# Projections and layer-norm transposes in two PSUM banks each behind the attention; x split one tile earlier; last output blocks finished one by one

**Profiler page.** One profiled execution on the slowest core, in us unless ns is written; L12 is line 12 of the kernel. 1 busy time (PEld: TensorE's weight loads), 2 busy tenths in 40 slices (PEclk: granted clock), 3 DMA queues, 4 the chain that ended last, 5 costly groups with the idle time before them and its releaser, 6 DMA issues.

```text
span 856.2 us, 13611 instructions
## 1 busy us (share of the span) xinstructions
PE 815.8 (95%) x4804; PEld 738.0 (86%) x4804; DVE 435.4 (51%) x1060; ACT 403.6 (47%) x889; POOL 331.8 (39%) x436
## 2 busy tenths in 40 slices
PE   7779799999999999999989999999999999999997
PEld 7657689898999989888879999999999999999996
DVE  6777787678777787765532222322322222332222
ACT  5867866677766767652322433322222223222222
POOL 5977886588666886622833520000000000000000
PEclk9998899999999999999999999999999999999999
DMA  7765543344434434304111301000000001000000
GB/s 263 219 190 157 144 132 120 107 134 135 136 103 112 138 100 133 108 1 148 37 63 32 117 1 38 1 1 37 1 1 38 1 1 38 1 0 37 1 1 37
DMA packets 42130, 65.52 MB, mean 77 GB/s; under 512 B 4880, under 2 KB 23824, under 8 KB 42064
## 3 DMA queue, kind: packets, MB, share of 16 engines
q1 hardware_dynamic: 42064, 64.66, 24.9%
HBM read 59.85 MB, written 4.79 MB: 75 GB/s over the span
## 4 chain that ended last, share of the span: by engine, by line
PE 84%; ACT 5%; DVE 4%; POOL 3%; issue 3%; DMA 1%; SPq 0%; ACTq 0%; DVEq 0%; POOLq 0%
PE psum L964 11%; PE psum L935 10%; PE psum L986 8%; PE psum L984 8%; PE psum L985 8%; PE psum L1002 8%; PE psum L1003 8%; PE psum L1001 8%; PE psum L902 5%; PE psum L869 4%; PE psum L852 2%; PE psum L853 2%; PE psum L948 2%; ACT prob L1305 2%; ACT p_hi L1328 1%
## 5 line engine op out<-in xcount | busy, mean ns | idle before, releaser
L1259 DVE SCALAR_TENSOR_TENSOR act<-act,psum 128x384 f32<-128x384 f32 x96 | 53.2, 554 | 288.2 <-ACT act L1418 288.2
L1418 ACT ACTIVATE act<-psum,three 128x384 f32<-128x384 f32 x96 | 55.9, 582 | 287.2 <-PE psum L986 287.2
L984 PE MATMUL psum<-x_hi,w_hi 128*128 128x384 f32 x384 | 129.9, 338 | 1.6 <-DVE x_lo L1212 1.6
L986 PE MATMUL psum<-x_hi,w_lo 128*128 128x384 f32 x384 | 130.1, 339 | 0.0
L985 PE MATMUL psum<-x_lo,w_hi 128*128 128x384 f32 x384 | 129.5, 337 | 0.0
L1003 PE MATMUL psum<-w_hi,g_lo 128*128 128x512 f32 x288 | 113.9, 395 | 0.0
L1002 PE MATMUL psum<-w_lo,g_hi 128*128 128x512 f32 x288 | 113.7, 395 | 0.0
L1001 PE MATMUL psum<-w_hi,g_hi 128*128 128x512 f32 x288 | 112.0, 389 | 0.0
L1328 ACT ACTIVATE p_hi<-psum 128x384 fp32r<-128x384 f32 (+1 forms) x120 | 58.5, 502 | 79.2 <-PE psum L869 46.5
L1305 ACT ACTIVATE prob<-prob,nmax 128x128 f32<-128x128 f32 (+4 forms) x144 | 83.5, 581 | 21.6 <-DVE nmax L1103 20.8
L1121 DVE TENSOR_TENSOR p_lo<-psum,p_hi 128x384 fp32r<-128x384 f32 (+1 forms) x120 | 67.2, 571 | 40.3 <-ACT p_hi L1328 40.0
(11 more groups left out here) (110 smaller groups left out, 1843.9 us busy)
## 6 DMA issues: line engine op xcount, KB each, us to landing
qk_raw<-qk SPq DMA_DIRECT2D x32, 480.0 KB, 3.5
bias<-cum_dram SPq DMA_DIRECT2D x88, 128.0 KB, 3.5
qk_raw<-qk SPq DMA_DIRECT2D x24, 256.0 KB, 2.6
v_raw<-v_rows SPq DMA_DIRECT2D x32, 160.0 KB, 2.7
bias_tail<-cum_dram SPq DMA_DIRECT2D x32, 144.0 KB, 3.9
out<-out_sb SPq DMA_DIRECT2D x6, 768.0 KB, 3.6
w_raw<-w_in SPq DMA_DIRECT2D x16, 256.0 KB, 3.3
w_raw<-w_out SPq DMA_DIRECT2D x16, 256.0 KB, 3.9
```

Of the source, the lines that this page charges most:

```text
L984: pe.matmul(ps, w2_hi[f][:, cols], xh, start=(c_ == 0), stop=False)
L986: last = pe.matmul(ps, w2_lo[f][:, cols], xh, start=False, stop=(c_ == NC - 1))
```

**Timings so far.**

| what | value |
|---|---|
| time, median of 3 runs | 859.82 us (858.64 to 860.19) |
| profiled execution, its span | 856.2 us |
| TensorE busy | 815.8 us, 95% of the span |
| VectorE, ScalarE, GpSimd busy | 435.4, 403.6, 331.8 us |
| chain that ended last | PE 84%, ACT 5%, DVE 4%, POOL 3%, issue 3%, DMA 1% |
| PE waits for DVE xT (L1208), whole span | 2.4 us in 4 waits |
| PE waits for ACT prob (L1305), whole span | 12.0 us in 16 waits |

**Task.**

```python
attn = softmax(scale * q @ k.T + min(-(cum[i] - cum[j]), 0), causal)   # cum: running sum of max(s, 0)
x = (attn @ v)                       # 4 batches, 8 heads, 576 rows, 64 wide -> x: 2304 x 512
h = x @ moe_w_in                     # 512 -> 1024
solu = h * softmax(h)
ln = (solu - mean) / sqrt(var + 1e-6) * moe_g_ln
x = ln @ moe_w_out                   # 1024 -> 512
h = x @ moe2_w_in                    # 512 -> 2048
g = h * clip(h + 3, 0, 6) / 6
out = g @ moe2_w_out                 # 2048 -> 512
```

**Patch.** From slot 15 (`ALONE`) on, where no attention is left, projections alternate between banks 3 (`T_BANK`) and 2, and the second half of the layer-norm transposes goes to bank 4 (`O_BANK`); the waits follow the banks. In steps 1 and 2 of every slot, the piece of the hidden product now comes ahead of the transposes. The first group's x is split in the slots of tile 16 in place of those of tile 17. In the last group, the last two chunks are run block by block, and each block is copied and stored by itself.

```diff
+ALONE = min(t for t in range(NT) if STARTS[t] > ITEMS + 2)
...
-            return O_BANK if t == NT - 1 and part == 1 else L_BANK
+            return O_BANK if t + 1 >= ALONE and part == 1 else L_BANK
+
+        def away(q):
+
+            return q // 2 + 2 >= ALONE and q < NPJ - NC
+
+        def projected(q):
+
+            return bank((T_BANK, 2)[q % 2] if away(q) else L_BANK, PJW)
...
-            for g in range(NG):
+            for g in range(NG - 1):
...
-            sp.wait_ge(out_stored, 16 * NG)
+            sp.wait_ge(last_copied_act, 1)
+            sp.dma_start(out_g[NG - 1][:, 0, :], out_sb[:, 0, :]).then_inc(out_stored, 16)
+            sp.wait_ge(last_copied_dve, 1)
+            sp.dma_start(out_g[NG - 1][:, 1, :], out_sb[:, 1, :]).then_inc(out_stored, 16)
+            sp.wait_ge(last_copied_act, 2)
+            sp.dma_start(out_g[NG - 1][:, 2, :], out_sb[:, 2, :]).then_inc(out_stored, 16)
+            sp.wait_ge(out_stored, 16 * (NG + 2))
...
-                    wait(pe, x2_done, 2 * (t - 1))
-                wait(pe, lnT_lo_done, 2 * t + part)
+                    wait(pe, x2_done, min(2 * (t - 1), 2 * (ALONE - 2)))
+                if ln_bank(t, part) == O_BANK:
+                    pe.wait_ge(x_done, UNITS)
+                    pe.wait_ge(lnT_lo_done, 2 * t)
+                elif t >= ALONE:
+                    pe.wait_ge(lnT_lo_done, 2 * (t - 1) + 1)
+                else:
+                    wait(pe, lnT_lo_done, 2 * t + part)
...
-                    pe.wait_ge(lnT_lo_done, max(4 * (g + 1), min(2 * (q // 2 + 2), 2 * NT)))
-                    wait(pe, x2_done, q)
+                    if away(q):
+                        pe.wait_ge(lnT_lo_done, 4 * (g + 1))
+                        probs_copied(ITEMS)
+                        pe.wait_ge(x2_done, q - 1)
+                    else:
+                        pe.wait_ge(lnT_lo_done, max(4 * (g + 1), min(2 * (q // 2 + 2), 2 * NT)))
+                        wait(pe, x2_done, q)
...
-                    last = pe.matmul(bank(L_BANK, PJW), w, x, start=(n == 0), stop=(n == 23))
+                    last = pe.matmul(projected(q), w, x, start=(n == 0), stop=(n == 23))
...
+                if j == 2:
+                    pe.wait_ge(x2_done, NPJ - NC)
...
+            def last_outputs():
+
+                for k in range(GT):
+                    rows = slice(k * P, (k + 1) * P)
+                    for f in range(NF2 - 2, NF2):
+                        if k == 0:
+                            pe.wait_ge(g_lo_done, NF2 * (NG - 1) + f + 1)
+                        gh, gl = g_hi[f % 2][:, rows], g_lo[f % 2][:, rows]
+                        pe.matmul(bank(4 + k), gh, w2_hi[f][:, NC * P:], start=False, stop=False)
+                        pe.matmul(bank(4 + k), gh, w2_lo[f][:, NC * P:], start=False, stop=False)
+                        last = pe.matmul(bank(4 + k), gl, w2_hi[f][:, NC * P:], start=False, stop=(f == NF2 - 1))
+                    last.then_inc(out_last, 1)
...
+                if r in (0, 1, 2):
+                    hidden(t, H_PARTS[r][0], H_PARTS[r][1])
                 if r in (1, 2) and t >= 1:
                     transpose_ln(t - 1, r - 1)
-                if r in (0, 1, 2):
-                    hidden(t, H_PARTS[r][0], H_PARTS[r][1])
...
-            for f in range(NF2 - 2, NF2):
-                output(NF2 * (NG - 1) + f, NG - 1, f)
+            last_outputs()
...
-                dve.tensor_copy(xT[:, d, PJW * g:PJW * (g + 1)], bank(L_BANK, PJW)).then_inc(x2_done, 1)
+                dve.tensor_copy(xT[:, d, PJW * g:PJW * (g + 1)], projected(q)).then_inc(x2_done, 1)
...
-                if t == NT - 1 and r in (1, 2, 4, 5):
+                if t == NT - 2 and r in (1, 2, 4, 5):
                     split_x2(0, (1, 2, 4, 5).index(r))
...
-            copy_out(NG - 1)
+            dve.wait_ge(out_stored, 16 * (NG - 1))
+            dve.wait_ge(out_last, 2)
+            dve.tensor_copy(out_sb[:, 1, :], bank(5)).then_inc(last_copied_dve, 1)
...
-                if t == NT - 1 and r in (1, 2, 4, 5):
+                if t == NT - 2 and r in (1, 2, 4, 5):
                     split_x2(0, (1, 2, 4, 5).index(r))
...
-            copy_out(NG - 1)
+            sc.wait_ge(out_stored, 16 * (NG - 1))
+            sc.wait_ge(out_last, 1)
+            sc.activation(out_sb[:, 0, :], bank(4), ACT.Copy).then_inc(last_copied_act, 1)
+            sc.wait_ge(out_last, 3)
+            sc.activation(out_sb[:, 2, :], bank(6), ACT.Copy).then_inc(last_copied_act, 1)
```

More of the change, by code:

```diff
@@ L514, in build @@
         out_done = sem("out_done")
+        out_last = sem("out_last")
+        last_copied_act = sem("last_copied_act")
+        last_copied_dve = sem("last_copied_dve")
         out_copied_act = sem("out_copied_act")
```

**Predicted.** TensorE, busy for 95% of the span, was taken to set the time. Gains of 6.7 us behind the attention and 0.8 at the end, less 1.1 for stalls, left 6.4 us: 853.4 us, range 850.3 to 858.0.

**Outcome.** Change in run time: -0.6%.

| | before | after |
|---|---|---|
| time, median of 10 executions each | 859.23 us | 855.19 us |
| all times | 857.28 to 861.31 | 853.35 to 856.52 |
| profiled span | 856.2 us | 851.5 us |

The ratio is 0.994, with a 95% interval of 0.9927 to 0.9953: faster by 4.0 to 6.3 us. The medians differ by 4.0 us, which is the small end of this interval, the profiled spans by 4.7 us.

The account below looks back on a forecast made before the run.

Parts of the forecast that it names:

- Waits that were to disappear: Behind the attention, TensorE's waits go: one projection bank 1.8 us, last low part of x 1.6, last tile's transpose bank 1.9.
- The clock: Between 431 and 445 us, the granted clock stays at 1.00 instead of 0.88, bringing back about 1.4 us.
- The end: Last group: one copy instead of two, last store 1.0 us shorter, less a TensorE wait for g_lo; net 0.8 us.
- What it costs: Slots 16 and 17: two stalls, 1.1 us, from x's splits ahead of tile 16's softmax and norm and later transposes.
- The rival of a slower kernel: Every slot: ScalarE waits for transposes 0.9 us later; half a microsecond in each of 17, ending at 862 us; slower 0.06.

**Why the prediction was right in its direction and too large in its gain.**

The forecast was 853.4 us, a gain of 6.4 us on 859.8; measured were 855.2 beside 859.2, a gain of 4.0 us by the medians (4.0 to 6.3 by the interval) and 4.7 us by the profiled executions. The time lies inside the range of 850.3 to 858.0.

**Main cause of the gain.** TensorE no longer waits for the last low part of the first group's x (x_lo) ahead of the second MLP. With the split of x put back into tile 17's slots, and all else as in the change, the kernel took 860.7 us beside 859.7 for the kernel before: the gain was gone. TensorE then waited 4.6 us for x_lo, and the granted clock was 0.50 behind it. In the stretch behind the attention the moved split is worth 4.3 us (119.49 us without it, 115.21 with it); banks and order without it gave 0.35 us there (119.84 before). The new banks alone gave 859.47 us beside 859.7, the new order alone made it 863.78. The new order isn't needed for the gain: with the old one, and banks, split and end as changed, the kernel took 855.46 us. The moved split alone, on the kernel before, was not run, so how much it gives without the banks is open.

**Waits that were to disappear, 5.3 us (1.8 + 1.6 + 1.9).** Right: all are gone from the trace. Each of the three gaps between two projections, where TensorE waited for the one bank, shrank from 0.89 to 0.12 us from matmul to matmul, 2.3 us in all for the 1.8 of the forecast. But the gaps don't gain by themselves. With the new banks alone, two of the three came back as waits of 0.6 us at the transposes for es (the tile behind softmax and norm), since TensorE then reached them before VectorE was done, and the wait for x_lo rose from 1.6 to 3.7 us.

**The clock, 1.4 us.** Right: before, the granted clock was 0.60 between 440 and 443 us, behind waits of 1.6 and 1.9 us, and the twelve matmuls of a hidden chunk there took 3.3 us against 2.1. After, the clock is 1.00 from 431 to 445 us.

**The end, 0.8 us net.** Right in kind in all three terms: one copy less (0.5 us), a stall for g_lo of the last chunk (a wait of 0.57 us, forecast 0.7; the last matmul came 0.88 us later in all), and the smaller store, which ended 2.9 us after its issue in place of 4.5 (1.5 to 1.6 us less, where 1.0 was expected from the time of a load of 256 KB). Net 1.15 us in the two traces, and 0.94 us as a mean over five kernels with the new end and three with the old.

**What it costs, 1.1 us for two stalls.** This is the term that was mis-sized. The forecast put one stall each in slots 16 and 17, since the moved split lies ahead of tile 16's softmax and norm on VectorE and the transposes come later. The stalls were put in the right slots but measured 0.5 us in slot 16 and 1.5 us in slot 17, and a third of 1.0 us, for lnT_lo ahead of the last projections, was not foreseen: 3.0 us. What was missed is a collision. VectorE's subtraction of two operands in SBUF was held up while a GpSimd copy or subtraction of 128x512 ran; three of the four parts of the moved split took 1.44, 1.63 and 1.00 us in place of 0.55, and one g_lo (the low part of g, likewise from two operands in SBUF) took 1.56. With GpSimd's early weight splits turned into plain writes, each took 0.55 us, the stall of 1.5 us fell to 0.2, the one of 1.0 us went, and the stretch behind the attention was 2.27 us shorter. The 0.5 us in slot 16 stayed; it comes from the new order, and was not there with the old one. The rows of the kernel before showed it already: the four parts of the split took 1.50, 0.55, 0.78 and 0.56 us there. Moving work on VectorE was priced at its own length, and not by what GpSimd does at the new place.

**The rival of a slower kernel, half a microsecond lost in each of 17 slots.** The prediction named it for the new order of transposes and hidden product, which also holds beneath the attention, with ScalarE waiting at its queue for the later transposes. The cost is real and small: 1.3 us in all beneath the attention (288.80 us as a mean of five kernels with the new order, 287.47 of three with the old), 0.8 of it between projections 14 and 15, some of which is regained later. Where it can be seen, it comes through VectorE's queue and not ScalarE's: the row maximum that the exponential waits for starts 0.9 us later, half of that because a copy on VectorE took 0.87 us beside a GpSimd subtraction in place of 0.43. Where the rest of the 1.3 us arises is not shown. It had no term in the sum, where it belonged.

The terms as measured in the two profiled executions: 4.6 us gained behind the attention, where the forecast had 5.6 (6.7 less 1.1); 1.15 at the end, where it had 0.8; 1.1 lost up to slot 15, where it had nothing; in all 4.7 us. That the first is short by 1.0 us only, although the stalls were 1.9 us longer than forecast, is in part luck: the gaps gave 0.5 us more than forecast, and about 0.4 us are not assigned.

**What to carry to other kernels.**

A wait that ends when a buffer comes free may hide a dependent chain of nearly the same length: work out when the chain is done before counting the gap as gain. The second banks alone gave 0.2 us here, no more than the noise; with the split of x moved a tile earlier as well, the whole set gave 4 to 6. Price work that moves on VectorE by what GpSimd runs beside it at the new place, for the same subtraction took between 0.55 and 1.69 us. And when an order is changed everywhere for the sake of three slots, the others pay too: here 1.3 us.

**What the runs showed of the hardware.**

- VectorE and GpSimd hold each other up in some pairs of instructions. Whenever an x_lo (128x384, both inputs in SBUF, 0.55 us alone) started at least 0.02 us into a GpSimd copy or subtraction of 128x512, it ended 0.40 to 0.42 us behind that instruction. GpSimd's subtraction took 1.48 to 1.71 us in place of 1.29 where it started behind an x_lo or within 0.01 us of it. The page "SBUF — State Buffer" of the Trainium skill, section "Who interferes with whom", says that a "DVE instruction with two SBUF inputs contends with a GpSimd instruction that reads SBUF, not with one that only writes it"; the runs with GpSimd filling constants agree with both halves of this, 0.55 us beside a fill and 1.63 us beside a subtraction. In one place the traces differ from its words: the fourth x_lo started less than 0.1 us into a GpSimd instruction of 0.55 us that reads one number per partition (rstd, 128x1), and took 0.56 us in all eight traces.
- TensorE's granted clock fell from 1.00 to 0.50 (2.4 to 1.2 GHz) during a wait of 4.6 us and stayed there for about 5 us of full work behind it. Single waits of 2.1, 2.3, 2.7 and 3.7 us and the pair of 1.6 and 1.9 us, some 7 us apart, also brought it down to 0.50 for some microseconds (with waits of 0.65 us or less in the slots before some of them); waits of 1.5 and 1.0 us, 17 us apart, didn't. So a wait can cost more than its length: with the wait of 4.6 us, it was 11.6 us from the first matmul of projection 31 to that of the second hidden chunk (428.26 to 439.86), and 4.97 us in the changed kernel (428.69 to 433.66), which has no wait there. That is 6.6 us for a wait of 4.6.
